# The last stage's 182 contraction rows as 127 rows per unit and 55 rows of two units together

## What was changed

Each unit's contraction has 182 rows, a cosine and a sine part of 91 frequencies. Before, it is two matmuls of 91 rows. After, one matmul takes 127 rows (all 91 of the cosine part and the first 36 of the sine part), and the other 55 rows of two units stand together in one matmul of 110 rows and 196 (or 194) columns, whose table is block diagonal. VectorE therefore forms sums and differences of `pq` (127 rows) and of the new `pr` (110 rows). So that one operation serves both parts, the inverse is made with the sine half of opposite sign for the second of the two values per row, by two matmuls with a table each. A tile's rows are loaded by eight transfers in place of two. At the handover, the first 64 frequencies are loaded for the first tile in the loop before its end, and the last frequency is loaded from `bd` like the others, no longer from on-chip memory.

```diff
+KM = 36
+KR = K1 - KM
+MAIN = K1 + KM
+REST = 2 * KR
...
-            im = sb(c, "im", [128, 128])
+            im = sb(c, "im", [128, 2, 128])
...
-            d3 = sb(c, "d3", [K1, D3S, GN, 2, ROWS])
+            d3 = sb(c, "d3", [MAIN, D3S, 2, GN * ROWS])
...
-                    0: [("pq0", [K1, 2, 2, 2, D], F32), ("pq1", [K1, 2, 2, 2, D], F32)],
...
+                    0: [("pq0", [MAIN, 2, 2, D], F32), ("pr0", [REST, 2, D], F32), ("pq1", [MAIN, 2, 2, D], F32), ("pr1", [REST, 2, D], F32)],
...
+                    2: [("bb0", [MAIN, 2, 2, D], F32), ("br0", [REST, 2, D], F32), ("bb1", [MAIN, 2, 2, D], F32), ("br1", [REST, 2, D], F32)],
...
-        def load_late(eng, k, t):
-
-            for n in range(2):
-                row = 64 * t + 1 + n
-                eng.dma_start(pq[0][k:k + 1, t, :, n, :], evacuated(k)[row:row + 1, :, 0:D]).then_inc(pq_loaded[0], 16)
+        def load_pairs(eng, c, t, k0, k1):
+
+            q, b, row = c % RINGS, c % 2, c // 2 * 2 + 1 + 64 * t
+            eng.dma_start(pq[q][k0:k1, t, :, :], bd[k0:k1, t, b, row:row + 2, :]).then_inc(pq_loaded[q], 16)
+            if k0 < KM:
+                eng.dma_start(pq[q][K1 + k0:K1 + min(k1, KM), t, :, :], bd[k0:min(k1, KM), 1 - t, b, row:row + 2, :])\
+                   .then_inc(pq_loaded[q], 16)
+            if k1 > KM:
+                first = max(k0, KM)
+                for n in range(2):
+                    eng.dma_start(pr[q][n * KR + first - KM:n * KR + k1 - KM, t, :], bd[first:k1, 1 - t, b, row + n, :])\
+                       .then_inc(pq_loaded[q], 16)
...
+                if k in (K1 - 4, K1 - 2):
+                    for p in range(2):
+                        sp.wait_ge(b_stored[p], 64 // 2 * 16)
+                    load_pairs(sp, 0, (k - K1 + 4) // 2, 0, 64)
 
             store_b(K1 - 3)
             store_b(K1 - 2)
             for p in range(2):
                 sp.wait_ge(b_stored[p], (K1 - 3) // 2 * 16)
-            load_first(0, K1 - 3)
-            sp.wait_ge(b_evac, K1)
-            load_late(sp, K1 - 1, 0)
-            for p in range(2):
-                sp.wait_ge(b_stored[p], (K1 - 1) // 2 * 16)
-            load_first(K1 - 3, K1 - 1)
+            for t in range(2):
+                load_pairs(sp, 0, t, 64, K1 - 3)
             store_b(K1 - 1)
-
             for p in range(2):
                 sp.wait_ge(b_stored[p], KTOT[p] * 16)
-
-            def load_rows(c, t, slot, n, row):
-
-                sp.dma_start(pq[c % RINGS][:, t, :, slot:slot + n, :], bd[:, :, c % 2, row:row + n, :])\
-                  .then_inc(pq_loaded[c % RINGS], 16)
+            load_pairs(sp, 0, 0, K1 - 3, K1)
...
                 if g < NG - 1:
-                    load_rows(c, 0, 0, 2, g * 2 + 1)
-                    load_rows(c, 1, 0, 2, g * 2 + 65)
+                    for t in range(2):
+                        load_pairs(sp, c, t, 0, K1)
                 else:
-                    load_rows(c, 0, 0, 1, 63)
-                    load_rows(c, 1, 0, 1, 127)
-                    load_rows(c, 0, 1, 1, 0)
-                    load_rows(c, 1, 1, 1, 64)
+                    sp.wait_ge(conv_ready, c - RINGS + 1)
+                    for t in range(2):
+                        load_slot(c, t, 63 + 64 * t)
+                        load_row(c, t, 64 * t)
...
-                pe.matmul(b_ps[:, p, :, :], im[:, :], Y[:, p, :, :], start=True, stop=True).then_inc(b_ready, 1)
+                pe.matmul(b_ps[:, p, 0, :], im[:, 0, :], Y[:, p, 0, :], start=True, stop=True)
+                pe.matmul(b_ps[:, p, 1, :], im[:, 1, :], Y[:, p, 1, :], start=True, stop=True).then_inc(b_ready, 1)
...
-                for n in range(GN):
-                    sign, pair = n // 2, n % 2
-                    if g == NG - 1 and pair:
-                        re, im_ = pq[q][:, sign, 0, 1, :], pq[q][:, sign, 1, 1, :]
-                    else:
-                        re, im_ = bb[q][:, 1 - sign, 0, pair, :], bb[q][:, sign, 1, pair, :]
-                    y, w = y_ps[:, OFF[n]:OFF[n + 1]], WIDTHS[n]
-                    pe.matmul(y, re, d3[:, g % D3S, n, 0, 0:w], start=True, stop=False)
-                    mm = pe.matmul(y, im_, d3[:, g % D3S, n, 1, 0:w], start=False, stop=True)
+                for sign in range(2):
+                    w = OFF[2 * sign + 2] - OFF[2 * sign]
+                    pe.matmul(y_ps[:, OFF[2 * sign]:OFF[2 * sign + 2]], br[q][:, sign, :],
+                              d3[0:REST, g % D3S, 1, 2 * sign * ROWS:2 * sign * ROWS + w], start=True, stop=False)
+                    for pair in range(2):
+                        n = 2 * sign + pair
+                        main = pq[q][:, sign, 1, :] if g == NG - 1 and pair else bb[q][:, sign, pair, :]
+                        mm = pe.matmul(y_ps[:, OFF[n]:OFF[n + 1]], main, d3[:, g % D3S, 0, n * ROWS:n * ROWS + WIDTHS[n]],
+                                       start=False, stop=(pair == 1))
                 mm.then_inc(conv_ready, 1)
...
-                if j == first_tile(i, 10, 6) and i + 1 < NT:
+                if j == first_tile(i, 11, 6) and i + 1 < NT:
...
-                if k == K1 - 1:
-                    act.wait_ge(b_evac, k + 1)
-                    load_late(act, k, 1)
...
+            for p in range(2):
+                act.wait_ge(b_stored[p], KTOT[p] * 16)
+            load_pairs(act, 0, 1, K1 - 3, K1)
...
-            def pair_sum(c):
+            def combined(c, sign, op):
                 q = c % RINGS
-                dve.wait_ge(pq_loaded[q], 32 * (c // RINGS + 1) + (32 if c // 2 == NG - 1 else 0) + (96 if q == 0 else 0))
+                rest = KR if c // 2 == NG - 1 else REST
+                dve.tensor_tensor(bb[q][:, sign, :, :], pq[q][:, 0, :, :], pq[q][:, 1, :, :], op)
+                return dve.tensor_tensor(br[q][0:rest, sign, :], pr[q][0:rest, 0, :], pr[q][0:rest, 1, :], op)
+
+            def pair_difference(c):
+                q = c % RINGS
+                dve.wait_ge(pq_loaded[q], 128 * (c // RINGS + 1) + (64 if c // 2 == NG - 1 else 0) + (192 if q == 0 else 0))
                 if c >= RINGS:
                     dve.wait_ge(conv_ready, c - RINGS + 1)
-                dve.tensor_tensor(bb[q][:, 0, :, :, :], pq[q][:, 0, :, :, :], pq[q][:, 1, ::-1, :, :], ALU.add)
-
-            def pair_difference(c):
-                q = c % RINGS
-                dve.tensor_tensor(bb[q][:, 1, :, :, :], pq[q][:, 0, :, :, :], pq[q][:, 1, ::-1, :, :],
-                                  ALU.subtract).then_inc(bb_ready, 1)
+                combined(c, 0, ALU.subtract)
+
+            def pair_sum(c):
+                combined(c, 1, ALU.add).then_inc(bb_ready, 1)
...
-                    if j == first_tile(i, 5, 0):
+                    if j == first_tile(i, 6, 0):
+                        pair_difference(i + 1)
+                    if j == first_tile(i, 8, 4):
                         pair_sum(i + 1)
-                    if j == first_tile(i, 7, 4):
-                        pair_difference(i + 1)
-                    if j == first_tile(i, 12, 8):
+                    if j == first_tile(i, 13, 8):
                         gate(i + 1)
-                    if j == first_tile(i, 14, 12):
+                    if j == first_tile(i, 15, 12):
                         z_low(i + 1)
...
-    idft2 = np.concatenate([np.cos(t3)[:, :65], np.sin(t3)[:, 1:64]], 1).astype(f)
+    idft2 = np.stack([np.concatenate([np.cos(t3)[:, :65], sign * np.sin(t3)[:, 1:64]], 1) for sign in (-1, 1)], 1).astype(f)
...
+    stage3 = np.zeros((NG, MAIN, 2, GN, ROWS))
+    stage3[:, :K1, 0], stage3[:, K1:, 0] = dft3[:, :, :, 0], dft3[:, :KM, :, 1]
+    rest = np.zeros((NG, REST, GN * ROWS))
+    for n in range(GN):
+        at = n // 2 * 2 * ROWS + n % 2 * WIDTHS[n]
+        rest[:, n % 2 * KR:(n % 2 + 1) * KR, at:at + WIDTHS[n]] = dft3[:, KM:, n, 1, :WIDTHS[n]]
+    stage3[:, :REST, 1] = rest.reshape(NG, REST, GN, ROWS)
+    dft3 = stage3.reshape(NG, MAIN, 2, GN * ROWS).astype(f)
```

More of the change, by code:

```diff
@@ L147, in build @@
                 for name, shape, dt in {
-                    0: [("pq0", [K1, 2, 2, 2, D], F32), ("pq1", [K1, 2, 2, 2, D], F32)],
-                    1: [("pq2", [K1, 2, 2, 2, D], F32), ("pq3", [K1, 2, 2, 2, D], F32)],
-                    2: [("bb0", [K1, 2, 2, 2, D], F32), ("bb1", [K1, 2, 2, 2, D], F32)],
-                    3: [("bb2", [K1, 2, 2, 2, D], F32), ("bb3", [K1, 2, 2, 2, D], F32)],
+                    0: [("pq0", [MAIN, 2, 2, D], F32), ("pr0", [REST, 2, D], F32), ("pq1", [MAIN, 2, 2, D], F32), ("pr1", [REST, 2, D], F32)],
+                    1: [("pq2", [MAIN, 2, 2, D], F32), ("pr2", [REST, 2, D], F32), ("pq3", [MAIN, 2, 2, D], F32), ("pr3", [REST, 2, D], F32)],
+                    2: [("bb0", [MAIN, 2, 2, D], F32), ("br0", [REST, 2, D], F32), ("bb1", [MAIN, 2, 2, D], F32), ("br1", [REST, 2, D], F32)],
+                    3: [("bb2", [MAIN, 2, 2, D], F32), ("br2", [REST, 2, D], F32), ("bb3", [MAIN, 2, 2, D], F32), ("br3", [REST, 2, D], F32)],
```

(28 more changed lines are left out.)

## The program it belongs to

```python
def _attn_ref(x, v, pos_emb, w1, w2):          # x, v: 2 x 12480 x 128
    h_mlp = np.maximum(pos_emb @ w1, 0.0) @ w2
    h_filt = h_mlp * np.exp(-0.01 * np.arange(S))[:, None]
    Uf = np.fft.rfft(x * v, n=2 * S, axis=1)
    Hf = np.fft.rfft(h_filt, n=2 * S, axis=0)
    y = np.fft.irfft(Uf * Hf[None, :, :], n=2 * S, axis=1)[:, :S, :]
    return x * y

def _moe_ref(x, w_in, w_out, alpha):           # 24960 rows of 128, d_ff = 2048
    h = x @ w_in
    return (np.maximum(h, 0.0) + alpha * np.minimum(h, 0.0)) @ w_out
```

## Where the time went without the edit

| what | value |
|---|---|
| time, median of 3 runs (lowest, highest) | 1667.13 us (1663.13, 1667.97) |
| time of the profiled execution | 1665.7 us |
| its span | 1663.9 us |
| busy share of the span: PE, DVE, ACT, POOL | 99%, 81%, 72%, 29% |
| PE, 449 to 1630 us | busy 1177.48 of 1181.00 us, granted clock 1.00 |
| DVE, 449 to 1630 us | busy 959.32 us |
| DVE, 300 to 437 us | busy 132.32 of 137.00 us; PE 135.88 us |
| `zf<-y_ps,xgb`, the 64 gates | first start 448.2 us, last 1632.0 us |
| the last store `bd<-Y`, from issue to landing | 2.3 us |

### Its profile

The page is one execution under the profiler, slowest core; times in us unless marked ns, Lnnn a source line. Parts: engine busy times, 40 slices in busy tenths (PEclk is TensorE's granted clock), DMA queues, the critical chain, the costliest instruction groups (busy, mean ns, idle before and its releaser), DMA issues.

```text
span 1663.9 us, 27012 instructions
## 1 busy us (share of the span) xinstructions
PE 1644.2 (99%) x9545; PEld 1582.7 (95%) x9545; DVE 1340.6 (81%) x2109; ACT 1191.5 (72%) x2265; POOL 481.6 (29%) x261
## 2 busy tenths in 40 slices
PE   8999999999999999999999999999999999999999
PEld 7899888888799999999999999999999999999998
DVE  5756899999788888888887888878888788887886
ACT  2344667677577777777777777777777777777776
POOL 0000000000034333344333444434444334443333
PEclk9999999999999999999999999999999999999999
DMA  7979689996602111111111211111111211112100
GB/s 213 288 240 289 188 231 298 291 276 181 176 25 65 46 45 45 51 58 45 45 45 53 62 45 45 45 57 52 45 45 45 62 53 45 45 45 63 45 20 15
DMA packets 158926, 167.66 MB, mean 101 GB/s; under 512 B 10440, under 2 KB 136936, under 8 KB 158792
## 3 DMA queue, kind: packets, MB, share of 16 engines
q1 hardware_dynamic: 158272, 165.75, 33.8%
q10 hardware_dynamic: 520, 0.18, 0.0%
HBM read 115.10 MB, written 50.79 MB: 100 GB/s over the span
## 4 chain that ended last, share of the span: by engine, by line
PE 95%; DVE 2%; DMA 2%; ACT 1%; issue 1%; ACTq 0%; SPq 0%; DVEq 0%
PE f_ps L629 11%; PE f_ps L631 11%; PE o_ps L646 11%; PE o_ps L644 11%; PE o_ps L645 11%; PE f_ps L630 11%; PE a_ps L540 7%; PE b_ps L596 4%; PE x_ps L565 4%; PE x_ps L566 4%; PE x_ps L567 4%; PE y_ps L620 3%; PE y_ps L619 3%; PE a_ps L524 1%; PE r_ps L514 1%
## 5 line engine op out<-in xcount | busy, mean ns | idle before, releaser
L906 DVE SCALAR_TENSOR_TENSOR gf<-ng,oma,f_ps 128x390 f32<-128x390 f32 x1024 | 611.7, 619 | 161.3 <-ACT ng L753 153.6
L504 POOL TENSOR_TENSOR gl<-gf,gh 128x780 fp32r<-128x780 f32 x255 | 481.0, 1886 | 865.7 <-ACT gh L757 865.7
L753 ACT ACTIVATE ng<-f_ps 128x390 f32<-128x390 f32 x1024 | 501.6, 491 | 204.3 <-PE f_ps L631 190.0
L757 ACT ACTIVATE gh<-gf 128x780 fp32r<-128x780 f32 x512 | 438.7, 857 | 73.1 <-DVE gf L906 68.6
L629 PE MATMUL f_ps<-zh,wa 128*128 128x390 f32 x1024 | 354.1, 346 | 1.9 <-DVE zl L896 1.9
L644 PE MATMUL o_ps<-gh,wa 128*128 128x390 f32 x1024 | 349.0, 341 | 2.7 <-DVE gl L911 1.5
L646 PE MATMUL o_ps<-gh,wa 128*128 128x390 f32 x1024 | 347.8, 340 | 0.0
L631 PE MATMUL f_ps<-zh,wa 128*128 128x390 f32 x1024 | 347.7, 340 | 0.0
L645 PE MATMUL o_ps<-gl,wa 128*128 128x390 f32 x1024 | 346.5, 338 | 0.0
L630 PE MATMUL f_ps<-zl,wa 128*128 128x390 f32 x1024 | 346.1, 338 | 0.0
L911 DVE TENSOR_TENSOR gl<-gf,gh 128x780 fp32r<-128x780 f32 x257 | 250.0, 973 | 67.7 <-ACT gh L757 59.7
(11 more groups left out here) (61 smaller groups left out, 1840.8 us busy)
## 6 DMA issues: line engine op xcount, KB each, us to landing
xvb<-in_xv SPq DMA_DIRECT2D x64, 392.0 KB
fm<-dft SPq DMA_DIRECT2D x91, 256.0 KB, 3.5
bd<-Bs SPq DMA_DIRECT2D x90, 256.0 KB, 3.7
pq<-bd SPq DMA_DIRECT2D x122, 182.0 KB
spill<-sp_sb SPq DMA_DIRECT2D x72, 192.0 KB, 4.1
A<-spill SPq DMA_DIRECT2D x36, 384.0 KB, 5.0
xgb<-in_xg SPq DMA_DIRECT2D x64, 195.0 KB, 2.9
out<-ob SPq DMA_DIRECT2D x64, 195.0 KB, 2.0
```

The lines of the kernel that those rows point to most:

```text
L504: pool.tensor_tensor(gl[:, p % GP, :, 0:W], gf[p % FP][:, :, 0:W], gh[:, p % GP, :, 0:W].bitcast(F32), ALU.subtract).then_inc(gl_pool, 1)
L753: act.activation(ng[:, q % NR, 0:W], f_ps[:, q % FR, 0:W], ACT.Relu, scale=-1.0).then_inc(ng_ready, 1)
L757: act.activation(gh[:, p % GP, :, 0:W], gf[p % FP][:, :, 0:W], ACT.Copy).then_inc(gh_ready, 1)
L906: dve.scalar_tensor_tensor(gf[p % FP][:, q % 2, 0:W], ng[:, q % NR, 0:W], oma[:, j:j + 1], f_ps[:, q % FR, 0:W], ALU.mult, ALU.add).then_i ...
```

## Expected

The prediction took TensorE to bound the last stage. From 1667 us, -15 (convolution), +1 (inverse) and +5 (handover) gave 1658; 1 more for a starved first tile made 1659 us, range 1653 to 1665.

## Measured

The kernel now needs 0.96% more time.

The changed kernel takes 1681.12 us (median of 4 runs, 1679.06 to 1682.95), against 1666.81 us before (median of 4 runs, the three of the table above and one more). The ratio is 1.0096 with a 95% interval of 1.0084 to 1.0108: slower by about 1%.

The account below looks back on a forecast made before the run.

Parts of the forecast that it names:

- the convolution: Last stage, TensorE: four small matmuls become two of 196 columns, 1.79 to 1.55 us per tile, 64 times: -15 us.
- the inverse: Inverse stage: two matmuls of 256 columns replace one of 512, about equal in time; 1 us added for 91 of them.
- the handover: Between inverse and last stage: last row stored and read back behind six more loads, so the first pair starts later: +5 us.
- a first tile that starves: Start of the last stage: 1 us added to the sum for a starved first tile.
- The strongest way to slower: TensorE idles 8 us at the handover, its clock falls, the inverse's extra weight loads aren't hidden: 1674 us; slower had chance 0.04.

## Review

### Why the prediction was wrong

The forecast was 1659 us, faster, from four terms: the convolution -15 us, the inverse +1 us, the handover +5 us, and 1 us for a first tile that starves. The measured time was 1681 us, 14 us slower than before.

**The step that failed is the sum: it has no term for the table's transfer.** The table is the last stage's cosines and sines, which SyncE loads once for two tiles; the change takes it from 91 to 127 rows. The forecast read the number of transfers and the time of their issues, and didn't ask how a transfer of 127 rows is carried out. It ran on one of the 16 transfer engines: the share of the engines fell to 0.06 at 25 GB/s, where it had been 0.85 to 1.0 at 197 to 340 GB/s around the loads of the tables of 91 rows. The table's packets moved one after the other, and each table took about 16 us (398 KB / 25 GB/s) instead of 1.7 to 2.7 us. Two tables are loaded in the last iterations of the inverse, from the queue that also stores the inverse's results. Those stores landed in 10.8 us (median) instead of 2.3, ScalarE waited 13.75 and 14.61 us for buffers to come free, and the inverse took 292.3 us instead of 264.9.

This is the main cause of the outcome, shown from both sides: with one row of zeros added to the table, 128 rows, the changed kernel took 1653.33 us (ratio to before 0.9928); with the table of the kernel before padded to 127 rows and nothing else changed, it took 1691.63 us (1.0152); padded to 128 rows, 1666.24 us (1.0002); padded to 97 rows, 1684.3 us (1.0116). The loads for the first tile that the change put into the loop are no cause: with them moved behind the loop, the changed kernel took 1685.84 us, and the inverse 294.2.

The Trainium skill, page DMA: Bandwidth & Descriptors, section "Why a DMA increments its semaphore by 16 and not by 1", states that a transfer uses the largest number of engines up to 16 that divides the slowest dimension of both its sides, and that 127 partitions get one. The traces agree: a share of 0.06 with 127 and with 97 rows, and no stall with 91 rows (13 by that rule) and with 128 (16).

**Why it hurts at the end of the inverse and nowhere else.** The same slow transfer is made 30 more times in the last stage, one for two tiles. It costs nothing there: first to last gate takes 1171.8 us with 127 rows and 1171.7 us with 128. The likely reason, read from the traces and not tested by a run: a tile has 18.6 us in which little is moved (53 GB/s on average, a share of 0.17), while in the inverse before the engines were busy to 0.84, and the results have two buffers at 2.95 us per frequency, so that a store 10 us late stops ScalarE. Whether the stores waited for their issue or for their own part on the busy engine was not separated.

**The other terms**, read from the changed kernel with 128 rows, where the stall is gone:
- Convolution: -15 us forecast, -12.1 us measured from first to last gate (1183.8 to 1171.7). In the steady state the step was right: 18.63 us between gates instead of 18.85 us.
- A starved first tile: +1 us forecast; the first two intervals between gates gave 1.5 us back (35.2 us instead of 33.7). Ahead of the second tile TensorE waited 1.74 us for its input instead of 1.22. Then the granted clock fell (0.66 at 470 to 472 us, 0.50 at 472 to 474), and the large matmuls started 0.325 us apart instead of 0.178. From that tile's first matmul to the next convolution 9.1 us passed instead of 7.6; before, the clock stayed at 1.00 there.
- Inverse in two matmuls of 256 columns: +1 us forecast, 264.7 us against 264.9 measured, so nothing that stands out.
- Handover: +5 us forecast, +3.0 us measured (9.0 to 12.0 us), and not as forecast. The loads and the round trip of the last frequency made the first pair only 1.9 us later (7.4 instead of 5.5 us after the inverse's last pass), because nine issues took 3.4 us together, where the forecast had 0.7 to 0.9 us each. The rest, some 1.1 us, lies between the first pair and the gate, where the first convolution ran at a granted clock of 0.50.
- Together the stages make -9.3 us. That this is near the forecast's net of -8 is in part luck: the last stage gained 2 us less than forecast, and the inverse and the handover cost 3 us less. The kernel took 12 us less than before; 3.3 us of its profiled span lie ahead of the inverse, in code that the change doesn't touch and where the profiles of kernels differ by as much anyway (168.7 to 174.3 us).

**The strongest way to slower that the forecast named**, the clock falling at the handover and unhidden weight loads, was not the cause of the outcome. The clock did fall in the handover with the table of 128 rows too, and that kernel was still 12 us faster than before; the inverse with its added weight loads took no longer than before (264.7 us). In the stall the clock fell as a consequence, after TensorE had run out of work. How much of the 27.4 us is the lower clock rather than the wait itself was not separated.

### What to carry to other kernels

When a change alters the row count of a transfer, ask first how the count divides: here 91 rows went well, 97 and 127 fell on a single engine, and one row of zeros (128) was worth 28 us. A slow transfer is paid for by what stands behind it in the queue, so look for it where buffers are few and transfers dense, and let the share of the transfer engines tell: 0.06 beside a full queue is one engine of 16. Here a table packed to 127 of 128 rows was better padded to the full count.

### What the runs showed of the hardware

- A single-engine transfer holds up the issue too: with the table of 127 rows, SyncE's issues behind it took 5.88, 3.96 and 9.38 us, where before they took 0.3 to 0.7 us. Stores and loads waited while the engines' mean share was 0.06.
- A row of the table, 3136 bytes, took some 0.125 us with 91, 97, 127 and 128 rows alike; what differed was how many rows moved at once. 127 rows took 16.3 us, 97 rows 12.8 us and 128 rows 2.0 us (the first table in each kernel).
- TensorE's granted clock fell from 1.00 (2.4 GHz) to 0.50 (1.2 GHz) in the stall, after TensorE had stood idle from about 426 to 430 us. It fell even in the short handover of the changed kernel with 128 rows. There, TensorE had nothing to do between its last `keep_busy` matmul and the first convolution (the wait before the latter was 4.2 us). The stretches around it:

```profile
440.00:442.00 2.00, 0.21 (x2) 0.00 (x0) 0.00 (x0) 0.00 (x0) 0.00 (x0) 1.00 0.27 76
442.00:444.00 2.00, 0.00 (x0) 0.00 (x0) 0.85 (x3) 0.00 (x0) 0.00 (x0) 0.83 0.29 80
444.00:446.00 2.00, 1.59 (x6) 1.62 (x7) 0.31 (x2) 0.00 (x0) 0.00 (x0) 0.50 0.38 113
448.00:450.00 2.00, 2.00 (x8) 1.90 (x7) 0.88 (x2) 0.53 (x1) 0.00 (x0) 0.50 0.43 131
450.00:452.00 2.00, 2.00 (x13) 2.00 (x12) 0.70 (x2) 1.22 (x3) 0.00 (x0) 0.96 0.36 107
```

  The first convolution took 3.0 us there (444.41 to 447.41), twice the 1.47 us of a later one. Before, with an idle gap of 2.2 us at the same place, the clock stayed at 1.00.
